# Filter logits: 32-column gate weights in four strips, followed by a selecting product

**Trace summary.** The page is one execution under the profiler, slowest core; times in us unless marked ns, Lnnn a source line. Parts: engine busy times, 40 slices in busy tenths (PEclk is TensorE's granted clock), DMA queues, the critical chain, the costliest instruction groups (busy, mean ns, idle before and its releaser), DMA issues.

```text
span 2222.3 us, 43710 instructions
## 1 busy us (share of the span) xinstructions
PE 2015.5 (91%) x12465; PEld 1615.0 (73%) x12466; DVE 1197.8 (54%) x3121; ACT 619.2 (28%) x1078; POOL 622.3 (28%) x634
## 2 busy tenths in 40 slices
PE   5879999999983999999899999999998499999996
PEld 2344554455542998999799998999897488889985
DVE  2245656556644556565655656565655455554543
ACT  1312322332211223222323222222322233332422
POOL 1102244323444133233233224223233122121212
PEclk7778989998976999999999999999999699999998
DMA  8866678667552122121212212121112223332311
GB/s 242 261 193 198 187 210 251 209 184 228 146 190 85 49 69 69 52 75 46 79 48 72 68 63 66 57 75 45 60 33 93 67 87 100 93 113 75 98 30 49
DMA packets 160816, 245.13 MB, mean 110 GB/s; under 512 B 21499, under 2 KB 122096, under 8 KB 160767
## 3 DMA queue, kind: packets, MB, share of 16 engines
q1 hardware_dynamic: 105163, 157.90, 23.9%
q0 software_dynamic: 29760, 50.81, 7.0%
q10 hardware_dynamic: 25844, 35.79, 5.3%
HBM read 144.25 MB, written 126.64 MB: 122 GB/s over the span
## 4 chain that ended last, share of the span: by engine, by line
PE 83%; DMA 6%; DVE 4%; issue 4%; POOL 1%; ACT 1%; DVEq 1%; POOLq 0%; SPq 0%; ACTq 0%
PE mix_p_o L1582 30%; PE mix_p_h L1564 15%; PE mix_p_t L1564 14%; PE p_c L877 5%; PE p_d L887 5%; PE p_b L863 4%; PE mix_p_t L1553 3%; PE p_l L915 3%; PE p_c L849 2%; DMA a_dram<-a_out 2%; PE p_t L899 1%; DMA region<-rows,idx 1%; DMA c_dram<-c_out 1%; POOL region L584 1%; DVE scan L230 1%
## 5 line engine op out<-in xcount | busy, mean ns | idle before, releaser
L1582 PE MATMUL mix_p_o<-mix_w_hi,mix_h_hi 128*128 128x266 f32 (+1 forms) x1855 | 534.9, 288 | 17.6 <-DVE mix_rows L1514 7.8
L1582 PE MATMUL mix_p_o<-mix_w_hi,mix_h_lo 128*128 128x266 f32 (+1 forms) x1832 | 521.0, 284 | 0.0
L1582 PE MATMUL mix_p_o<-mix_w_lo,mix_h_hi 128*128 128x266 f32 (+1 forms) x1832 | 520.5, 284 | 0.0
L1319 POOL DMA_INDIRECT out<-mix_rows,mix_out_idx x252 | 250.1, 993 | 441.6 <-DVE mix_rows L1516 344.7
L1582 PEld LDWEIGHTS mix_p_o<-mix_w_hi,mix_h_hi 128*128 128x128 f32 x1855 | 349.7, 189 | 23.1 <-DVE mix_rows L1514 8.4
L1315 POOL DMA_INDIRECT region<-mix_rows,mix_next_idx x168 | 164.0, 976 | 654.6 <-DVE mix_rows L1514 610.0
L1582 PEld LDWEIGHTS mix_p_o<-mix_w_hi,mix_h_lo 128*128 128x128 f32 x1832 | 344.5, 188 | 2.5
L1582 PEld LDWEIGHTS mix_p_o<-mix_w_lo,mix_h_hi 128*128 128x128 f32 x1832 | 345.7, 189 | 0.0
L1375 ACT ACTIVATE mix_h_hi<-mix_p_h 128x512 fp32r<-128x512 f32 x252 | 150.5, 598 | 578.5 <-PE mix_p_h L1564 576.8
L584 POOL DMA_INDIRECT region<-rows,idx x168 | 172.3, 1025 | 404.5 <-issue 404.5
L1476 DVE SCALAR_TENSOR_TENSOR mix_h_lo<-mix_p_h,mix_h_hi 128x512 fp32r<-128x512 f32 x252 | 173.2, 690 | 81.3 <-ACT mix_h_hi L1375 74.2
(11 more groups left out here) (200 smaller groups left out, 2732.7 us busy)
## 6 DMA issues: line engine op xcount, KB each, us to landing
mix_xin<-region SPq DMA_DIRECT2D x65, 520.0 KB, 3.7
stage<-w SPq DMA_DIRECT2D x32, 1024.0 KB, 5.2
a_dram<-a_out SPq DMA_DIRECT2D x48, 416.0 KB
c_dram<-c_out ACTq DMA_DIRECT2D x104, 192.0 KB
c_in<-c_dram SPq DMA_DIRECT2D x48, 416.0 KB
stage<-x_t ACTq DMA_DIRECT2D x36, 416.0 KB
b_in<-a_dram SPq DMA_DIRECT2D x16, 768.0 KB, 5.8
region<-zero_rows SPq DMA_DIRECT2D x16, 520.0 KB, 3.5
```

Of the source, the lines that this page charges most:

```text
L1319: pool.indirect_dma_start(out=out, out_offset=bass.IndirectOffsetOnAxis(ap=out_idx[:, par, n:n + 1], axis=0), in_=rows[:, par, n, Y:Y + D] ...
L1582: mm = nc.tensor.matmul(p_o[n % 2][:, 0:DX], h[:, f, tok], w[:, f], start=(f == 0 and i == 0), stop=(f == chunks - 1 and i == len(products ...
```

**Starting point.**

- time, median of 3: 2221.87 us (2212.61 to 2240.35)
- the profiled execution: 2224.03 us, span 2222.3 us
- PE, PEld busy: 2015.5 us (91%), 1615.0 us (73%)
- DVE, ACT, POOL busy: 1197.8, 619.2, 622.3 us
- chain that ended last: PE 83%, DMA 6%, DVE 4%, issue 4%, POOL 1%; `p_l` L915 3%
- PE busy in 250 to 350 us: 94.06 us of 100, granted clock 0.91
- PE busy in 600 to 650 us: 39.71 us of 50, granted clock 0.71

**Reference program.**

```python
X = np.fft.rfft(x, axis=1)                      # x: 8 x 2496 x 256, fp32
y = np.fft.irfft(X * (filt_r + 1j * filt_i)[None], n=x.shape[1], axis=1)
x = y.reshape(19968, 256)
logits = x @ w_gate                             # 256 x 8
expert_idx = np.argmax(logits, axis=1)
probs = softmax(logits); gate_w = probs[arange, expert_idx]
out = gate_w * relu(x @ w1[expert_idx]) @ w2[expert_idx]     # 1024 hidden
# then a second mixture layer with a skip score, a residual and its own gate
```

**Change tried.** The gate matrix, padded with zeros from 8 to 32 columns, becomes the weights. For a pair of steps (four groups) the transposed rows are the moving operand (104 columns), and each group writes its own strip of 32 partitions of a 128 x 104 PSUM region. ScalarE copies that to SBUF (`flat`), and one product with `flat` as weights and 32 selected columns of the identity as the moving operand turns it back into 104 x (4 groups x 8). Four instead of two buffers hold transposed rows. In the last batch the steps of routing the first half move within the loop of row copies.

```diff
+    PAIRS = GP // 2
+    def at_end(b, q):
+        return int(isinstance(b, int) and b == B - 1 and 4 * q >= H)
-        wg = sb("wg", [128, 2, E])
+        wg = sb("wg", [128, 2, SPAN])                    # SPAN = 32, PER = 4
-        row_t = sb("row_t", [128, 2, 4 * PA])
+        row_t = sb("row_t", [128, 4, 4 * PA])
+        flat = [sb(f"flat{i}", [128, PA]) for i in range(2)]
+        strip = k["ident"][:].rearrange("p (j l) -> p j l", j=PER)[:, :, 0:E]
...
+            nc.gpsimd.memset(wg[:], 0.0).then_inc(set_up, 1)
...
             def copy_t(b, gp):
                 act.wait_ge(t_done, GP * b + gp + 1)
-                if past(b, 1) or gp >= 2:
-                    act.wait_ge(logits_done, GP * b + gp - 1)
-                nc.scalar.activation(row_t[:, gp % 2], p_t[:, 0:4 * PA], ACT.Copy).then_inc(t_copied, 1)
+                if past(b, 1) or gp >= 4:
+                    act.wait_ge(flat_done, PAIRS * b + gp // 2 - 1)
+                nc.scalar.activation(row_t[:, gp % 4], p_t[:, 0:4 * PA], ACT.Copy).then_inc(t_copied, 1)
+            def copy_flat(b, q):
+                act.wait_ge(flat_done, PAIRS * b + q + 1)
+                if past(b, 1) or q >= 2:
+                    act.wait_ge(logits_done, PAIRS * b + q - 1)
+                nc.scalar.activation(flat[q % 2][:], p_flat[at_end(b, q)], ACT.Copy).then_inc(flat_copied, 1)
...
-            def logits(b, gp):
-                last = isinstance(b, int) and b == B - 1
-                pe.wait_ge(t_copied, GP * b + gp + 1)
+            def flat_logits(b, q):
+                pe.wait_ge(t_copied, GP * b + 2 * q + 2)
...
-                for i in range(2):
-                    for c in range(2):
-                        at = (2 * i + c) * PA
-                        mm = nc.tensor.matmul(to[:, 2 * gp + i], row_t[:, gp % 2, at:at + PA], wg[:, c],
-                                              start=(c == 0), stop=(c == 1))
-                mm.then_inc(logits_done, 1)
+                for c in range(2):
+                    for j in range(PER):
+                        at = (2 * (j % 2) + c) * PA
+                        mm = nc.tensor.matmul(p_flat[at_end(b, q)][j * SPAN:(j + 1) * SPAN], wg[:, c],
+                                              row_t[:, (2 * q + j // 2) % 4, at:at + PA], start=(c == 0), stop=(c == 1))
+                mm.then_inc(flat_done, 1)
+            def logits(b, q):
+                pe.wait_ge(flat_copied, PAIRS * b + q + 1)
+                to = p_l_end if at_end(b, q) else p_l
+                nc.tensor.matmul(to[:, 4 * q:4 * q + 4], flat[q % 2][:], strip,
+                                 start=True, stop=True).then_inc(logits_done, 1)
             def stage_bcd(b, d, banks_copied):
...
-                    if d is not None and 0 <= i - 4 < GP:
-                        logits(d, i - 4)
+                    if d is not None and i >= 5 and i % 2 == 1:
+                        flat_logits(d, (i - 5) // 2)
+                    if d is not None and i >= 6 and i % 2 == 0:
+                        logits(d, (i - 6) // 2)
                     if 1 <= i <= UP:
                         stage_c(b, i - 1, banks_copied)
+                if d is not None:
+                    logits(d, PAIRS - 1)
...
             for gp in range(GP):                         # VectorE, the last batch
                 copy_d(B - 1, gp)
                 if gp == 8:
                     shift_logits(*HALVES[0])
+                    choose_expert(*HALVES[0])
                 if gp == 9:
-                    choose_expert(*HALVES[0])
+                    weigh_rows(*HALVES[0])
                 if gp == 10:
-                    weigh_rows(*HALVES[0])
-            for t, lo, hi in HALVES:
-                if lo > 0:
-                    shift_logits(t, lo, hi)
-                    choose_expert(t, lo, hi)
-                    weigh_rows(t, lo, hi)
-                sum_groups(t, lo, hi)
-                place_rows(t, lo, hi)
-                take_places(t, lo, hi)
+                    sum_groups(*HALVES[0])
+                if gp == 11:
+                    place_rows(*HALVES[0])
+                    take_places(*HALVES[0])
+            route(*HALVES[1])
...
-                if gp == 11:                             # TensorE, the last batch
+                if gp == 10:
                     ranks(*HALVES[0])
```

More of the change, by code:

```diff
@@ L399, in p_a @@
             return p_c[gp % 2]
-        p_l = ps("p_l", [PA, 512])[:, 0:G * E].rearrange("p (g e) -> p g e", e=E)
-        p_l_end = p_c[1][:, 0:G * E].rearrange("p (g e) -> p g e", e=E)
+        p_ll = [ps("p_l", [128, 512])[:], p_cc[:, 1]]
+        p_l, p_l_end = (x[0:PA, 0:G * E].rearrange("p (g e) -> p g e", e=E) for x in p_ll)
+        p_flat = [x[:, 512 - PA:] for x in p_ll]
         p_p = ps("p_p", [128, 512])[:, 0:2 * G * E].rearrange("p (a g e) -> p a g e", a=2, e=E)
@@ L422, in filter_stage @@
         t_done, t_copied, logits_done = sem("t_done"), sem("t_copied"), sem("logits_done")
+        flat_done, flat_copied = sem("flat_done"), sem("flat_copied")
         shifted_ready, exp_done, chosen = sem("shifted_ready"), sem("exp_done"), sem("chosen")
@@ L541, in sync @@
             sp.dma_start(tok[:], c_tok).then_inc(consts_in, 16)
-            sp.dma_start(wg[:], w_gate.rearrange("(c p) e -> p c e", c=2)).then_inc(consts_in, 16)
-            sp.wait_ge(set_up, 5)
+            sp.wait_ge(set_up, 6)
+            sp.dma_start(wg[:, :, 0:E], w_gate.rearrange("(c p) e -> p c e", c=2)).then_inc(consts_in, 16)
             sp.dma_start(wg2[:, :, 0:E], w_gate2.rearrange("(c p) e -> p c e", c=2)).then_inc(wg2_in, 16)
@@ L587, in scatter @@
                     ).then_inc(scattered[g // 4], 16)
-            pool.wait_ge(set_up, 5)
+            pool.wait_ge(set_up, 6)
             pool.wait_ge(sign_in, 16)
@@ L648, in beside_bcd @@
                         copy_t(d, i - 3)
+                    if d is not None and i >= 5 and i % 2 == 1:
+                        copy_flat(d, (i - 5) // 2)
                     if d is None and i == A_AT:
@@ L692, in scalar @@
                 copy_t(B - 1, gp)
+                if gp >= 2 and gp % 2 == 0:
+                    copy_flat(B - 1, (gp - 2) // 2)
                 if gp == 6:
@@ L697, in scalar @@
                     exp(*HALVES[0])
+            copy_flat(B - 1, PAIRS - 1)
             exp(*HALVES[1])
@@ L754, in shift_logits @@
                 link = Chain(dve, gate_step, CHAIN_A * t, t + 1)
-                dve.wait_ge(logits_done, GP * (B - 1) + hi // 2 if hi - lo < G else GP * t + GP)
+                dve.wait_ge(logits_done, PAIRS * (B - 1) + hi // 4 if hi - lo < G else PAIRS * t + PAIRS)
                 shift(link, nc.vector, logits_of(lo)[:, lo:hi], mx[:, lo:hi], shifted[:, lo:hi], PA, hi - lo, shifted_ready)
@@ L804, in vector @@
             dve.wait_ge(consts_in, 16 * 6)
-            dve.wait_ge(set_up, 5)
+            dve.wait_ge(set_up, 6)
             for m in range(2):
@@ L809, in vector @@
             nc.vector.tensor_copy(k["ones_r"][:], k["ones"][:]).then_inc(set_up, 1)
-            dve.wait_ge(set_up, 9)
+            dve.wait_ge(set_up, 10)
             beside_bcd(1, 0)
@@ L817, in vector @@
             nc.vector.memset(end_rows[:, :, D:], 0.0).then_inc(set_up, 1)
-            dve.wait_ge(set_up, 10)
+            dve.wait_ge(set_up, 11)
             route(B - 2)
@@ L901, in transpose_d @@
                 mm.then_inc(t_done, 1)
-            def logits(b, gp):
-                last = isinstance(b, int) and b == B - 1
-                pe.wait_ge(t_copied, GP * b + gp + 1)
-                if gp == 0 and past(b, 1):
+            def flat_logits(b, q):
+                pe.wait_ge(t_copied, GP * b + 2 * q + 2)
+                if q == 0 and past(b, 1):
                     pe.wait_ge(chosen, b)
-                if last and 2 * gp == H:
+                if at_end(b, q) and 4 * q == H:
                     pe.wait_ge(c_copied, UP * B)
-                to = p_l_end if last and 2 * gp >= H else p_l
-                for i in range(2):
-                    for c in range(2):
-                        at = (2 * i + c) * PA
-                        mm = nc.tensor.matmul(to[:, 2 * gp + i], row_t[:, gp % 2, at:at + PA], wg[:, c],
-                                              start=(c == 0), stop=(c == 1))
-                mm.then_inc(logits_done, 1)
+                for c in range(2):
[9 more added lines that the diff above has]
+                                 start=True, stop=True).then_inc(logits_done, 1)
             def stage_bcd(b, d, banks_copied):
@@ L978, in tensor @@
             pe.wait_ge(consts_in, 16 * 6)
-            pe.wait_ge(set_up, 5)
+            pe.wait_ge(set_up, 6)
             stage_bcd(1, 0, 3 * GP)
@@ L1000, in tensor @@
                     transpose_d(B - 1, gp - 1)
-                if gp >= 2:
-                    logits(B - 1, gp - 2)
+                if gp >= 3 and gp % 2 == 1:
+                    flat_logits(B - 1, (gp - 3) // 2)
+                if gp >= 4 and gp % 2 == 0:
```

(4 more changed lines are left out.)

**Effect.** The edit saved 1.2% of the run time.

The kernel after the change takes 2195.34 us (median of 4 runs, 2192.25 to 2196.18); before, measured beside it, 2219.14 us (4 runs, 2212.61 to 2240.35). The ratio is 0.9883, with a 95% interval of 0.9856 to 0.9909: about 24 us, or 1.2%, faster. The profiled execution took 2195.37 us, its span is 2193.6 us, 28.7 us under the span of before.

The account below looks back on a forecast made before the run. TensorE was taken to bound the filter; some 15 us saved over seven pipelined batches, and in the last batch 3 us from earlier scatters and 2 us from weight loads, made about 20 us: 2203 us predicted, range 2184 to 2224.

Parts of the forecast that it names:

- The path: Filter: TensorE, busy 94% of 250 to 350 us, sets the pace, so shortening its stream shortens the batch.
- The size of the saving: Filter logits: a pair of steps falls from 1.50 to 1.00 us, saving 3.0 us a batch.
- The scaled row: Look-ahead's four strips, 228 ns an instruction with 512 columns, scaled by columns and clock: some 36 ns for 104 columns.
- the supposed floor: Logits' strip products: a floor expected above the scaled 36 ns, hence an estimate of 50 ns an instruction.
- What was given back: Batch's end: TensorE waits for ScalarE's copy between the last strips and the selecting product, 0.77 us.
- The forecast net: Pipelined batches: saving less the wait at the batch's end, 2.2 us a batch, some 15 us over seven batches.
- The last batch: GpSimd's 24 scatters start 3 us earlier; saved weight loads at the slower clock are worth 2 us more.
- The other side: Filter logits: strips do not overlap, 94 ns or more an instruction; 14 us slower in all, about 2236 us.

Follow-up runs that it names:

- the other pair of profiles: Kernel before the change with only the last batch's routing in the new order, 2218.74 us, and kernel after it with the old order there, 2198.27 us.

**Why the kernel became faster, and by no more.**

**The cause.** Overlap of the four column strips. The old logits cost 94 ns an instruction (8 instructions in 0.75 us), the new ones 31 ns (16 in 0.50 us), and the product that turns the result back 0.22 us; four groups of rows cost 0.72 us in place of 1.50 us. With the 0.10 us by which the transposes ahead of the strips became longer, TensorE's stream is 0.69 us shorter a pair (8.20 to 7.51 us from one stage C to the second one after it). When eight more products a pair were added in the four strips, they cost 22 ns an instruction and the kernel 2208.9 us; the same eight, all in one strip, cost 87.5 ns an instruction and the kernel 2250.98 us, slower than before the change. Exchanging the operands without overlap would have gained nothing: 87.5 ns for 94 an instruction, 1.40 us a pair for 1.50, and 0.22 us for turning the result back on top. The Trainium skill, page TensorEngine Tiling (Array Packing), section Performance Considerations, names such a swap of the stationary and the moving operand, with four column tiles where the side that moved is 32 wide. Its section Overview gives up to a factor of four for a dimension of 32 or less; the trace agrees, as this case's two added sets of products differ by 1.40 us against 0.35 us, a factor of 4.0. That the column strips and not the shared PSUM addresses of the one-strip products make this factor is argued and not tested alone: full transposes that write four different places are 88 ns apart as well.

**The path.** The forecast said that TensorE sets the pace in the filter (busy 94% of a stretch of 100 us), so that a shorter stream shortens the batch. That held, at a discount. Between the two kernels with added products, 50.4 us of TensorE's time made 42.1 us of the kernel's. Of the 40.4 us that the logits' busy time fell, or some 33 us by the distance between starts (0.69 us over 48 pairs), 23.8 us arrived in the median.

**The size of the saving.** The forecast took 50 ns a strip instruction, from a floor that it only supposed over the 36 ns scaled from the look-ahead's 512-column strips, and 1.00 us a pair. Measured: 31 ns and 0.72 us. It took 0.20 us for the selecting product; measured 0.22. It put the neighbours at no change; the transposes ahead of the strips took 0.10 us more, and no run shows why. So 0.69 us a pair were saved in place of 0.50, 4.1 us a batch in place of 3.0. The scaled row was nearer than the supposed floor.

**What was given back.** The forecast counted 0.8 us a batch, TensorE waiting for ScalarE's copy between the last strips and the selecting product. The copy itself is 0.38 us a batch, but the wait for the last transposed rows grew too, 3.3 to 6.0 us in five batches, because the selecting product of 0.22 us lies ahead of it where a step of 0.75 us did (the wait in one batch went from 0.77 to 1.30 us); together 0.9 us a batch. So this term was right in size by luck: the wait that it named is half of it. A term was missed: stage D waits for VectorE's row copy behind the scatters of the batch before, and a stream that arrives sooner waits longer. In two pairs of profiles that wait grew from 3.4 to 9.0 us and from 2.6 to 5.4 us in five batches, 0.6 to 1.1 us each; VectorE's own wait for the scatters did not grow (16.2 and 14.1 us in the first pair). Two errors thus stood against each other, a saving 1.1 us a batch too small and a wait put at nothing, so that 4.1 less 0.9 less 0.6 to 1.1 makes 2.1 to 2.6 us a batch. The forecast net of 2.2 us, near by luck in part, came out at 2.3 us in one pair of profiles (11.5 us in five) and 4.1 us in the other (20.4 us).

**The last batch.** This step failed. The forecast had the scatters start 3 us earlier by the new order of routing, and 2 us more saved by the strips at the slower clock there. Measured from the batch's first D, the first scatter came at 48.85 us in place of 50.91: 2.1 us for both together. With the old order put back it was 49.39 us, and the kernel took 2198.27 us; the new order on the old logits gave 51.44 us and a time of 2218.74 us against 2218.11. So the 3 us of the new order did not come: it moved the first scatter by half a microsecond, earlier with the strips and later without them. Its worth in time beside the strips is 2.9 us by the medians and some 8 us by the ratios to before, with intervals that overlap. The strips alone moved the first scatter by 1.5 us (50.91 to 49.39). Two waits stand in the way: TensorE's wait for the DMA of the next layer's weights rose from 3.74 to 7.61 us, and on VectorE, ahead of the first half's sums, came a wait for ScalarE's exponentials, which the forecast did not look at. The change moved VectorE's weighing one row copy forward and left ScalarE's exponentials where they were, behind ScalarE's tenth copy. The wait is 2.11 us after the change and 2.27 us with the new order on the old logits, and with the old order it is not there:

```profile
633.67 0.25 DVE L214 TENSOR_REDUCE total<-exps 104x12 f32<-104x96 f32 x1 [2.11 <-ACT exps L636]
```
```profile
665.01 0.25 DVE L214 TENSOR_REDUCE total<-exps 104x12 f32<-104x96 f32 x1 [2.27 <-ACT exps L626]
```

What each of the two waits took was not measured apart. In all, the forecast had 15 us from the pipelined batches and 5 us from the last one, and the 23.8 us measured lie near that sum partly by chance: the strips saved more than forecast, and the missed wait and the last batch took from it.

**The other side.** Slower by 2 us a batch was forecast if strips with such short loads did not overlap. The products added in one strip show the price of that case, 87.5 ns an instruction; in the four strips the premise did not hold, with 22 ns.

**What stays open.** The profile of before and that of after differ by 28.7 us, the medians by 23.8. Of the 28.7 us, 4.8 lie ahead of the first product of stage D (134.47 against 129.70 us), where the change has put nothing on TensorE, and 1.8 behind the last batch's first scatter. The first batch's stretch from D to its first scatter took 67.7 us before and 61.6 us after the change, but 62.1 and 61.7 us in the other pair of profiles. So nothing is read from that batch. How much of the given-back time is the scatters' and how much the clock's is not settled either: with the ranks products moved three products earlier the kernel after the change took 2184.56 us, but 8.6 of the 13.2 us that five batches became shorter were busy time at a granted clock of 0.94 in place of 0.91.

**What to carry to other kernels.**

Where a product moves only a few columns against a full load of weights, count the distance between starts, not the duration of one instruction; if the fixed operand can be narrowed to 32 columns, make it the weights and put four independent products in the four strips, for the exchange pays by the overlap: without it, 1.62 us would have stood against 1.50 us here. Before summing such a saving, list what TensorE will reach sooner: here 40.4 us of TensorE's time gave 23.8 us, and the waits that grew are those for two ScalarE copies at each batch's end, for VectorE's row copy behind the scatters of the batch before, and for a weight DMA in the last batch. When a step moves forward on one engine, look at what it reads from the others: the weighing that was moved on VectorE met exponentials that ScalarE still made in the old place.

**What the hardware showed unexpectedly.**

- Column strips overlap in one array, loads included, with only 104 moving columns: 22 ns an added instruction in four strips, 87.5 ns in one, which is the whole factor of four. The forecast had supposed a floor.
- Eight moving columns cost no less than 104: 94 ns an instruction with loads of 104 columns, 87.5 ns for 104 columns moving over loads of 32 in one strip.
- After idle time near a batch's start TensorE ran at the lower of its two levels, 1.2 GHz, for some microseconds. In the timeline after the change it is busy 1.48 of the 3.50 us from 404.00 at a granted clock of 1.00. A wait of 2.10 us ends there, and the stage behind it takes 1.80 us at a granted clock of 0.58; from 409.20 to 411.00 us the clock is 0.50, from 412.20 to 414.00 us 1.00, and there the same stage takes 1.11 us. So an idle time can cost more than itself; that a move pays in busy time through this was seen with the earlier ranks products (0.91 to 0.94), and not isolated:

```profile
407.59 1.80 PE L895 MATMUL p_c<-filtered,mc 64*96 64x256 f32 x8 [2.10 <-DVE filtered L746]
...
412.26 1.11 PE L895 MATMUL p_c<-filtered,mc 64*96 64x256 f32 x8
```
```profile
407.60:409.20 1.60, 1.60 (x8) 0.92 (x8) 1.57 (x4) 0.00 (x0) 1.29 (x2) 0.58 0.86 323
```
